# Batch 0's attention heads sent whole through the one head pipeline, q and k in one tile, values in four parts

### What is the reference?

```python
scores = scale * np.matmul(q, k.transpose(0, 1, 3, 2))
mask = (pos[:, None] // 64) >= (pos[None, :] // 64)
scores = np.where(mask, scores, -1e9)
attn = np.exp(scores - scores.max(-1, keepdims=True))
attn = attn / (attn.sum(-1, keepdims=True) + 1e-09)
x = np.matmul(attn, v)                   # [B, H, S, 64] -> tokens x 512
h = np.maximum(np.maximum(x @ w1, x @ w2), x @ w3)   # 512 -> 768
x = h @ w_out                                        # 768 -> 512
h = x @ w_in                                         # 512 -> 2048
out = (h * np.cos(h)) @ w_out2                       # 2048 -> 512
```

### What does the change do?

The early pass goes. All heads of batch 0 run whole through the pipeline, which starts at once; periods 0 to 10 hold no group (at most three filler matmuls of 512 columns each), periods 11 to 34 hold 5 and 6 in turn, 132 in all as before. Weights are loaded three pieces a period in periods 1 to 8 and split in periods 7 to 13. q and k of a head lie side by side: one ScalarE split in place of two, now without the scale, which moves into the exponential; two copies between partitions per head in place of three; the values of two heads come by three transfers in place of four. q's low part and the split of v move to GpSimd. The values' product has four parts with a semaphore each, so that a step of exponentials waits only for the part that read its place. The chunks of batch 0 become two of 288 tokens in place of 256 and 320. Cut to the core:

```diff
+QK = PAD + S + S + PAD
...
-STEPS = {True: {"1": (0, 2), "2": (2, 4), "3": (4, 6), "4": (6, 7)}, False: {"1": (1, 3), "3": (4, 6), "4": (6, 7)}}
-T_BANK = {True: {"1": 0, "2": 1, "3": 0, "4": 1}, False: {"1": 1, "3": 0, "4": 1}}
-
-VALUES = {"A": (3, 0), "B": (4, 1, 6, 2, 5)}
-
-
-E_TILES = (0, 1)
-E_KEYS = [P, 2 * P]
-E_AT = [0, P]
-E_TURNS = [(0, 0), (0, 1), (1, 1)]
-E_COLS = 3 * P
-E_VALUES = [(0, 0, 0, CUT), (1, CUT, P, P)]
+STEPS = {"1": (0, 2), "2": (2, 4), "3": (4, 6), "4": (6, 7)}
+T_BANK = {"1": 0, "2": 1, "3": 0, "4": 1}
+
+
+VALUES = {"A": (3, 0), "B": (4, 1), "C": (2,), "D": (5, 6)}
+READ = {"1": "B", "2": "C", "3": "D", "4": "D"}
 O_AT = 256
 
 
-CHUNKS = [(0, 0, CUT), (0, CUT, S - CUT)] + [(b, c * S // 2, S // 2) for b in range(1, B) for c in range(2)]
+CHUNKS = [(b, c * S // 2, S // 2) for b in range(B) for c in range(2)]
...
-LAG = {"x1": 1, "x2": 1, "x3": 1, "x4": 1, "vA": 2, "vB": 2, "take": 2, "sum": 2, "inv": 2, "inv_out": 2, "inv_in": 2,
+LAG = {"x1": 1, "x2": 1, "x3": 1, "x4": 1, "vA": 2, "vB": 2, "vC": 2, "vD": 2, "take": 2, "sum": 2, "inv": 2, "inv_out": 2, "inv_in": 3,
        "norm": 3, "norm_high": 3, "norm_low": 3, "split": -1, "load": -1, "load_v": -1}
-PE_PERIOD = ["vA", "vB", "s1", "s0", "x1", "x2", "G1", "s4", "x3", "G3", "x4", "m", "G2"]
-DVE_PERIOD = ["s1", "s0", "x1", "x2", "G1", "s4", "x3", "norm", "G3", "x4", "inv", "norm_low", "low", "G2", "W1", "W2"]
-ACT_PERIOD = ["W1", "take", "x1", "x2", "G1", "x3", "G3", "x4", "m", "norm_high", "split", "G2", "W2", "split_v"]
-POOL_PERIOD = ["G1", "G3", "low", "split_v", "G2"]
-SP_PERIOD = ["copy", "load", "sum", "load_v", "G1", "G3", "m", "inv_out", "inv_in", "G2", "W1"]
-
-G_SLOTS = [2, 2, 2, 2, 2, 2, 2, 2, 2, 2, 2] + [3, 3, 3, 3, 2, 3, 3, 2] + [5, 6, 5, 6, 5, 6, 5, 6] + [5, 6, 5, 6, 5, 6, 5, 6]
+PE_PERIOD = ["vA", "vB", "vC", "s1", "vD", "s0", "x1", "fill", "x2", "G1", "s4", "x3", "fill", "fill", "x4", "G3", "m", "G2"]
+DVE_PERIOD = ["s0", "s1", "x1", "x2", "G1", "s4", "G3", "x3", "norm", "inv", "x4", "norm_low", "G2", "W1", "W2"]
+ACT_PERIOD = ["W1", "x1", "x2", "take", "G1", "G3", "x3", "x4", "m", "split", "norm_high", "G2", "W2"]
+POOL_PERIOD = ["split_v", "q_low", "k_low", "G1", "G3", "G2"]
+SP_PERIOD = ["load", "copy", "copy_q", "inv_in", "sum", "load_v", "G1", "m", "G3", "W1", "G2", "inv_out"]
+
+G_SLOTS = [0] * 11 + [5, 6, 5, 6, 5, 6, 5, 6] * 3
...
-W_EARLY_HIGH = {4: (0,), 5: (1,), 6: (2,)}
-W_EARLY_LOW = {8: (0, 1), 9: (2,)}
-W_HIGH = {0: (3, 4, 5), 1: (6, 7, 8, 9), 2: (10, 11, 12), 3: (13, 14, 15), 4: (16, 17, 18), 5: (19, 20, 21), 6: (22, 23)}
-W_LOW = W_HIGH
-
-W_AHEAD = 18
-W_LOADS = {0: range(W_AHEAD, N_P1)}
+W_SPLIT = {7: (0, 1), 8: (2, 3), 9: (4, 5, 6), 10: (7, 8, 9), 11: (10, 11, 12, 13, 14), 12: (15, 16, 17, 18, 19), 13: (20, 21, 22, 23)}
+W_LOADS = {n: range(3 * n - 3, 3 * n) for n in range(1, 9)}
...
-EARLY_LAG = {"scores": -1, "exp": 0, "norm": 0, "turn": 1, "values": 2, "take": 3}
-EARLY_SPLITS = {-2: (("split", 0),), -1: (("split", 1), ("split_v", 0)), 0: (("split", 2),), 2: (("split_v", 1),)}
-PE_EARLY = ["scores", "turn", "values"]
-DVE_EARLY = ["take", "scores", "norm", "turn"]
-ACT_EARLY = ["exp", "turn", "values"]
-
-
-def early(step, names, weights=()):
-    for a in range(-2, H + 3):
-        for name in names:
-            if 0 <= a - EARLY_LAG[name] < H:
-                step(name, a - EARLY_LAG[name])
-        for name, n in EARLY_SPLITS.get(a, ()):
-            step(name, n)
-        for p in dict(weights).get(a, ()):
-            step("weights", p)
-        if a == FIRST_SPLIT:
-            step("first", 0)
-
-
-
 WARM = 12
-
-FIRST_SPLIT = 4
+FILL = 512
+
+ZEROED = 7
...
-            if 0 <= item < N_MAIN and (whole(item) or name not in ("x2", "vA")):
-                if item >= FIRST_ITEM.get(name, 0):
-                    step(name, item)
-
-
-
-FIRST_ITEM = {"load": 2, "load_v": 1, "split": 1, "low": 1, "copy": 1}
+            if FIRST_ITEM.get(name, 0) <= item < N_MAIN:
+                step(name, item)
+
+
+
+FIRST_ITEM = {"load": 2, "load_v": 1, "split": 1}
...
-        q_hm = sb("q_hm", [P, 2, PAD + S], F32R, at=att_at)
-        k_hm = sb("k_hm", [P, 3, S + PAD], F32R)
-        q_hh = sb("q_hh", [P, 2, S], F32R)
-        q_at = place[0]
-        q_lm = sb("q_lm", [P, 3, PAD + S], F32R)
-        k_at = place[0]
-        k_lh = sb("k_lh", [P, 3, S + PAD], F32R)
+        assert place[0] == att_at
+
+
+
+        qk_hm = sb("qk_hm", [P, 2, QK], F32R, at=att_at)
+        q_hm, k_hm = qk_hm[:, :, 0:PAD + S], qk_hm[:, :, PAD + S:]
+        q_lm = sb("q_lm", [P, 2, PAD + S], F32R)
+        qk_at = place[0]
+        qk_hl = sb("qk_hl", [P, 3, QK - PAD], F32R)
+        q_hh, k_lh = qk_hl[:, :, 0:S], qk_hl[:, :, S:]
         after = place[0]
 
-        q_raw = sb("q_raw", [P, 3, PAD + S], at=q_at)
-        k_raw = sb("k_raw", [P, 3, S + PAD], at=k_at)
+        qk_raw = sb("qk_raw", [P, 3, QK - PAD], at=qk_at)
...
             def load(n):
                 b, h = n // H, n % H
-                q0 = first_loaded(n)
                 if n >= 3:
                     sp.wait_ge(turned["4"], n - 2)
-                sp.dma_start(q_raw[0:D, n % 3, PAD + q0:], qT[b, h, :, q0:]).then_inc(qk_loaded[n % 2], 16)
-                sp.dma_start(k_raw[0:D, n % 3, 0:S], kT[b, h]).then_inc(qk_loaded[n % 2], 16)
+                sp.dma_start(qk_raw[0:D, n % 3, 0:S], qT[b, h]).then_inc(qk_loaded[n % 2], 16)
+                sp.dma_start(qk_raw[0:D, n % 3, S:2 * S], kT[b, h]).then_inc(qk_loaded[n % 2], 16)
 
             def copy(n):
-                s, q0 = n % 2, first_loaded(n)
-                sp.wait_ge(q_high, n + 1)
-                sp.wait_ge(k_high, n + 1)
-                if n >= 2:
-                    sp.wait_ge(turned["4"], n - 1)
-                q, k = q_hm[0:D, s, PAD + q0:].bitcast(F32), k_hm[0:D, n % 3, 0:S].bitcast(F32)
-                sp.dma_start(q_hh[0:D, s, q0:].bitcast(F32), q).then_inc(qk_copied[s], 16)
-                sp.dma_start(q_hh[D:P, s, q0:].bitcast(F32), q).then_inc(qk_copied[s], 16)
-                sp.dma_start(k_lh[D:P, n % 3, 0:S].bitcast(F32), k).then_inc(qk_copied[s], 16)
+                sp.wait_ge(qk_high, n + 1)
+                sp.dma_start(qk_hl[D:P, n % 3, 0:2 * S].bitcast(F32),
+                             qk_hm[0:D, n % 2, PAD:PAD + 2 * S].bitcast(F32)).then_inc(qk_copied[n % 2], 16)
+
+            def copy_q(n):
+                sp.wait_ge(q_low, n + 1)
+                sp.dma_start(q_hh[0:D, n % 3, :].bitcast(F32), q_hm[0:D, n % 2, PAD:].bitcast(F32)
+                             ).then_inc(qk_copied[n % 2], 16)
 
             def maxima(n):
                 sp.wait_ge(m_high, n + 1)
-                sp.dma_start(q_lm[D:D + 1, n % 3, :].bitcast(F32), m_t[:, n % 2, :]).then_inc(m_loaded[n % 2], 16)
+                sp.dma_start(q_lm[D:D + 1, n % 2, :].bitcast(F32), m_t[:, n % 2, :]).then_inc(m_loaded[n % 2], 16)
 
             def load_v(n):
-                b, h, s = n // H, n % H, n % 2
+
+                b, h = n // H, n % H
                 if n >= 2:
-                    sp.wait_ge(v_low, n - 1)
-                sp.dma_start(v_raw[:, s, 0:4, :],
-                             v[b, h, 0:4 * P, :].rearrange("(t p) d -> p t d", p=P)).then_inc(v_loaded[s], 16)
-                sp.dma_start(v_raw[0:S - 4 * P, s, 4, :], v[b, h, 4 * P:S, :]).then_inc(v_loaded[s], 16)
+                    sp.wait_ge(v_low, n)
+                for s in range(2):
+                    sp.dma_start(v_raw[:, s, 0:4, :], v[b, h + s, 0:4 * P, :].rearrange("(t p) d -> p t d", p=P)
+                                 ).then_inc(v_loaded, 16)
+                sp.dma_start(v_raw[0:S - 4 * P, :, 4, :], v[b, h:h + 2, 4 * P:S, :].rearrange("s p d -> p s d")
+                             ).then_inc(v_loaded, 16)
...
-            load_early_qk(0)
-            load_early_qk(1)
-            load_early_qk(2)
             load(0)
-            for p in range(6):
-                load_weights(p)
+            load(1)
             load_v(0)
-            load(1)
-            for p in range(6, W_AHEAD):
-                load_weights(p)
-            sp.wait_ge(marked, 3)
-            copy_rows(q_hm, q_lm)
-            copy_rows(q_lm[:, 1:3, :], q_lm)
-            copy_rows(k_hm[:, 1:3, :], k_hm)
-            copy(0)
+
+            sp.wait_ge(rows_zero, ZEROED)
+            sp.wait_ge(rows_set, 2)
+            rows = slice(D, D + 1 + MARKS)
+            sp.dma_start(qk_hm[rows, 1, :].bitcast(F32), qk_hm[rows, 0, :].bitcast(F32)).then_inc(rows_copied, 16)
+            rows = slice(D + 1, D + 1 + MARKS)
+            sp.dma_start(q_lm[rows, :, :].bitcast(F32),
+                         q_hm[rows, 0:1, :].bitcast(F32).broadcast_to([MARKS, 2, PAD + S])).then_inc(rows_copied, 16)
...
-            def early_scores(a):
-                pe.wait_ge(e_q_low, EARLY_OF[a // 2] + 1)
-                pe.wait_ge(e_k_low, EARLY_OF[a // 2] + 1)
-                if a >= 4:
-                    pe.wait_ge(e_exped, a - 3)
```

(217 more changed lines are left out.)

260 lines of the change are left out of this document (42 added, 218 removed).

### What did one profiled run look like?

How to read it: one execution, slowest core, us unless ns; L and a number is a source line. 1 busy time by engine, 2 the same in 40 slices (tenths; PEclk the granted TensorE clock), 3 DMA queues, 4 the chain that set the end, 5 groups by cost and what they waited for, 6 DMA issues and landing times.

```text
span 944.6 us, 15994 instructions
## 1 busy us (share of the span) xinstructions
PE 917.8 (97%) x5658; PEld 853.6 (90%) x5658; DVE 562.7 (60%) x1175; ACT 547.5 (58%) x1151; POOL 140.4 (15%) x137
## 2 busy tenths in 40 slices
PE   7979999999999999999999999999999999999998
PEld 6868789989999999999999989999999999999996
DVE  6767766776654646543111388666576576576564
ACT  4567666666555545543233388666566566566564
POOL 2023332232131221211154100000000000000000
PEclk7589999999999999999999999999999999999999
DMA  9343444334332332310411150010100100200000
GB/s 239 85 130 80 100 111 126 90 90 124 83 89 80 79 92 68 89 52 19 156 63 46 49 189 1 22 46 1 65 3 0 67 0 0 67 0 0 34 1 33
DMA packets 69119, 62.99 MB, mean 67 GB/s; under 512 B 31851, under 2 KB 51595, under 8 KB 69057
## 3 DMA queue, kind: packets, MB, share of 16 engines
q1 hardware_dynamic: 66801, 61.59, 24.0%
q10 hardware_dynamic: 2256, 0.59, 0.3%
HBM read 38.99 MB, written 9.50 MB: 51 GB/s over the span
## 4 chain that ended last, share of the span: by engine, by line
PE 86%; ACT 5%; DVE 4%; issue 3%; DMA 1%; SPq 1%; POOLq 0%; POOL 0%; ACTq 0%
PE M_ps L756 8%; PE M_ps L757 8%; PE M_ps L758 8%; PE S_ps L835 4%; PE S_ps L834 4%; PE S_ps L833 4%; PE O_ps L811 3%; PE O_ps L809 3%; PE O_ps L810 3%; PE M_ps L811 3%; PE M_ps L809 3%; PE M_ps L810 3%; PE S_ps L672 3%; PE O_ps L729 3%; PE M_ps L766 3%
## 5 line engine op out<-in xcount | busy, mean ns | idle before, releaser
L756 PE MATMUL M_ps<-x,w_h 128*128 128x288 f32 (+2 forms) x576 | 175.7, 305 | 0.0
L758 PE MATMUL M_ps<-x,w_h 128*128 128x288 f32 (+2 forms) x576 | 172.0, 299 | 0.0
L757 PE MATMUL M_ps<-x,w_l 128*128 128x288 f32 (+2 forms) x576 | 172.0, 299 | 0.0
L756 PEld LDWEIGHTS M_ps<-x,w_h 128*128 128x128 f32 x576 | 110.4, 192 | 1.1
L757 PEld LDWEIGHTS M_ps<-x,w_l 128*128 128x128 f32 x576 | 110.6, 192 | 0.0
L758 PEld LDWEIGHTS M_ps<-x,w_h 128*128 128x128 f32 x576 | 110.5, 192 | 0.0
L1305 ACT ACTIVATE away<-rest 128x384 f32<-128x384 f32 x96 | 50.5, 526 | 98.9 <-DVE rest L1063 98.9
L933 DVE TENSOR_REDUCE neg_max<-S_ps 128x1 f32<-128x320 f32 (+4 forms) x144 | 66.2, 506 | 63.0 <-PE S_ps L672 63.0
L947 DVE TENSOR_TENSOR pt_l<-T_ps,pt_h 128x384 fp32r<-128x384 f32 (+3 forms) x120 | 68.9, 574 | 55.1 <-ACT T_ps L1219 54.7
L1218 ACT ACTIVATE pt_h<-T_ps 128x384 fp32r<-128x384 f32 (+3 forms) x120 | 60.3, 502 | 56.4 <-PE T_ps L712 56.0
L835 PE MATMUL S_ps<-w_s,g_l 128*128 128x512 f32 x192 | 76.3, 397 | 0.0
(11 more groups left out here) (153 smaller groups left out, 2313.5 us busy)
## 6 DMA issues: line engine op xcount, KB each, us to landing
q_hh<-q_hm SPq DMA_DIRECT2D x48, 144.0 KB, 3.0
k_raw<-kT SPq DMA_DIRECT2D x32, 144.0 KB, 3.1
w_raw<-w SPq DMA_DIRECT2D x18, 256.0 KB, 6.1
k_lh<-k_hm SPq DMA_DIRECT2D x32, 144.0 KB, 3.1
y_raw<-y_d SPq DMA_DIRECT2D x6, 768.0 KB, 4.6
out<-o_out SPq DMA_DIRECT2D x18, 256.0 KB, 2.1
v_raw<-v SPq DMA_DIRECT2D x32, 128.0 KB, 2.4
win_raw<-w_in SPq DMA_DIRECT2D x16, 256.0 KB, 6.7
```

The source lines that it names most:

```text
L756: mm(o, w_h, x_h, start=k == 0, stop=False)
L757: mm(o, w_l, x_h, start=False, stop=False)
L758: last = mm(o, w_h, x_l, start=False, stop=k == KM - 1)
```

### How fast was the old version?

| | before |
|---|---|
| median of 3 runs | 945.94 us |
| the profiled execution, its own time | 946.35 us |
| its span in the trace | 944.6 us |
| mean granted TensorE clock | 0.974 |
| PE busy | 917.8 us (97%) |
| DVE / ACT / POOL busy | 562.7 / 547.5 / 140.4 us |
| DMA | 69119 packets, 62.99 MB |
| chain that ended last | PE 86%, ACT 5%, DVE 4%, issue 3% |

### Did it help?

Change in run time: -0.93%.

The changed kernel takes 937.18 us (median of 4 runs, 936.15 to 937.67) against 945.93 us (944.9 to 946.72): a ratio of 0.9907, 95% interval 0.989 to 0.9924. It is faster by 8.8 us; the forecast was 958 us and slower, and the range began at 938.

What follows compares the result with a forecast made beforehand. TensorE was taken to bound the kernel almost everywhere. To 946 us it added 6 for period 11 starting at about 106 against a break-even of 100, and 6 for half-clock stretches: about 958 us, range 938 to 982.

Steps and rivals of the forecast that it cites:

- The saving of fewer transfers, four value parts and a moved query split: Later periods: this work sits on engines TensorE does not wait for later; no time was credited in the sum.
- The periods without groups: Ten periods after 13 us: about 9 us each at full clock, 10 with weight pieces; period 11 starts at about 106.
- half-clock stretches: Thinly filled start: stretches at half clock add 5 to 8 us before period 11, entered as 6 in the sum.
- the way to the other side: Start: value parts and fillers hold the clock, periods take 7.5 us, period 11 starts near 90: 936 us; faster 0.24.
- The break-even: Start of period 11: about 138 us before; moved groups cost 38 us later, so it must start at about 100.
- The earlier first maxima: Start: without the early pass, the first head's maxima are turned at about 13 us instead of 48.6.
- the saturated later stage: Later periods: TensorE is saturated, with heads and groups sharing 240 us from 200 to 440 us.
- the direction of the moved groups: Later periods: they carry the 22 groups taken from the first eleven periods, costing 38 us on a saturated engine.

### Why was the prediction wrong?

**The main cause of the outcome.** Removing the early pass and rebuilding the start brings the first head's maxima from 48.6 to 10.6 us, 38.0 us earlier: 28.8 of them with the removal alone, 9.2 with the new start. The 22 groups taken from the first eleven periods come back later, on a saturated TensorE, and the stretch that takes them grows by 31.9 us. What decides is whether the ten periods without groups, now 90.3 us, are held near the 93.9 us that ten periods took with groups. That needs two parts of the change at once: a value product whose first parts do not wait for the fourth low part (VectorE's output of the last step of exponentials), and a transfer queue that issues the next head's load first and fetches the inverse of the sums a period later. With the whole value product again made to wait for the fourth low part, the changed kernel took 969.6 us; with the old order of the queue alone, 958.9 us; with both parts missing and only the early pass removed, 969.2 us. In the old pipeline without the early pass, the value parts by themselves changed little (967.6 us); the new order of the queue added to them brought 952.7 us, still slower than the 945.6 us of the kernel before. The new start (9.2 us) and the fillers (some 4 us) take it below.

**The step that failed: "The saving of fewer transfers, four value parts and a moved query split is on engines that TensorE does not wait for later."** The prediction put these parts at nothing. For the saturated stage that holds: TensorE is busy for 40.00 of 40 us from 240 to 280 us in both kernels. But in the periods without groups TensorE has slack and is kept waiting, and there each of two parts, taken out of the changed kernel by itself, costs tens of us: the early start of the value product 32 us, the order of the queue 22 us. I had judged these parts by the saturated stage and credited them nothing in the other. Of "fewer transfers" the smaller number proved minor and the order the larger: the old pipeline with three copies a head and the splits where they were, the value parts and the new order took 9.56 us a period, the changed kernel without its fillers 9.62 us.

This step alone does not give the 21 us between 958 and 937. They come from two sizes in the sum.

**The periods without groups: 11 us.** The prediction let the first maxima be turned at 13 us, gave each period without groups 9 us at full clock, 10 with weight pieces, and added 5 to 8 us for half-clock stretches, so that period 11 would start at 112 us. Head 10's maxima, the last step of period 10 here, were turned at 101.0 us. The start came 2.4 us sooner, the ten periods took 90.3 us instead of 93, and the 6 us added for the clock were not there: the 9.04 us a period hold everything, at a mean granted clock of 0.92. That the length came out near 9 us is partly luck. It was reasoned from parts handed over between the engines, without the waits that the runs show: VectorE waits for the inverse to land (15.5 us from 11 to 101 us) before it makes the fourth low part, and the next head's load hangs on the queue. Without the value parts or the queue order that the prediction gave no credit, a period takes 11.2 to 12.0 us. The fillers, named only on the way to the other side, hold the clock: without them it was 0.78 in this stretch, and the time 941.0 us.

**The break-even: 10 us.** The prediction had period 11 start at 138 us now and the moved groups cost 38 us, and so put the break-even at 100. In the trace of the kernel before, period 11 starts with its value product at 144.8 us:

```profile
144.77 0.33 PE L729 MATMUL O_ps<-pt_h,v_s 128*65 128x256 f32 x1
```

From there to head 31's maxima it takes 274.8 us, the kernel after from head 10's maxima on 308.9: the 22 moved groups cost 34.1 us, not 38. (From mark to mark it is 21 groups and 31.9 us, since one group follows head 10's mark before.) The missing 4 us are in the chunks. The second chunk's 22 groups, 288 matmuls, have 288 columns instead of 320; by the 0.132 us that a matmul of 288 columns takes, an estimate of 4.2 us less. The measured break-even is 101.0 + 8.9, about 110 us. With 112 against a break-even of 100 I forecast 12 us of loss; it was 101 against 110.

**What held.** The earlier first maxima (38.0 us, I had 35 to 36), the saturated later stage, the direction of the moved groups. The way to the other side that I named had the right outcome, 936 us, for partly the right reason: fillers and value parts, but by periods of 9.04, not 7.5 us, with a break-even of 110 and without the queue. It came near the measured 937.2 by errors that cancel. Its chance of 0.24 was low for an outcome that hangs on the difference of two terms of nearly 40 us each.

**What stays open.** How much of the 9.2 us earlier start is due to the memsets on GpSimd and how much to the fewer rows to copy was not tried apart, nor was the place of the next load in the queue from the later fetch of the inverse, nor the new order of the queue in the old pipeline without the value parts. Why the early pass runs at half clock while recorded as busy is not settled either; with a warm-up up to 1 us before its first matmul the clock held until 14 us and was 0.50 from 20 to 40 us all the same.

### What carries over to other kernels?

Where a stage is about to lose its filler work, cost it anew from its own waits: parts that are worthless beside a saturated engine decide there. Look at what an in-order engine waits for between two outputs that another engine takes together (here a transfer's landing between the third and the fourth low part), and let the consumer start with the first. When a change to one limit does nothing, look for the second in series before dropping the first: the value parts alone gave 2 to 3 us in the old order of the queue and the old pipeline; in the changed kernel, taking them out cost 28 us, and moving their one wait 32.

### What was not expected of the hardware?

Waiting costs twice on TensorE: behind an idle stretch of 3.78 us the granted clock was 0.50 and the value matmuls of 320 columns started 0.27 us apart instead of 0.15; behind one of 1.56 us in the kernel after it was 0.50 as well. Fillers of 512 columns, three a period, held the granted clock at 0.92 instead of 0.78 from 11 to 101 us. And a recorded busy share does not by itself keep the clock up: in the early pass it stood at 0.50 with TensorE busy for 10.00 of 10 us, its matmuls being a mix of operands with 64 partitions and 64 to 256 columns, operands with 128 partitions and 128 to 512 columns, and transposes. Whether size, partitions or transposes matter was not tried.

Small transfers take nearly as long as large ones, and what is in flight beside them shows: between 11 and 101 us the sums and the inverse, 2.2 KB each, took 2.9 and 3.1 us from issue to landing in the changed kernel, with the DMA engines at a share of 0.69, and q and k, 144 KB each, 3.3 and 3.6 us. From 101 to 410 us, at a share of 0.32, the small ones took 2.6 and 1.7 us. In the kernel with the old order of the queue, which issues nothing behind the inverse until it has landed, it took 1.7 us at a share of 0.61 from 11 to 101 us. The Trainium skill, page "DMA: Bandwidth & Descriptors", section "Anatomy of one DMA — SWDGE (gpsimd) path", gives a fixed cost of about 2.0 us to a transfer issued by GpSimd; these go out by SyncE, and the measured 2.9 and 3.1 us of the loaded stretch lie above it, the 1.7 us below.
